# Linear attention with two gated layers behind it: projections in fp32 on half of TensorE's rows each, both heads' tails in one tile, and the first pairs laid out as a pipeline

**Profiler page.** The page is one execution under the profiler, slowest core; times in us unless marked ns, Lnnn a source line. Parts: engine busy times, 40 slices in busy tenths (PEclk is TensorE's granted clock), DMA queues, the critical chain, the costliest instruction groups (busy, mean ns, idle before and its releaser), DMA issues.

```text
span 1019.9 us, 12604 instructions
## 1 busy us (share of the span) xinstructions
PE 982.0 (96%) x4878; PEld 822.2 (81%) x4878; DVE 429.8 (42%) x767; ACT 412.3 (40%) x949; POOL 220.0 (22%) x226
## 2 busy tenths in 40 slices
PE   6777999999999999999999999999999999999998
PEld 5556788778888878888888998888888888888898
DVE  4566555575446564554322334223222422422332
ACT  3565456645445445453222465223222322322232
POOL 5353557552322233200000284000000000000000
PEclk8778999999999999999999999999999999999999
DMA  6411343221211212001000162000000100100010
GB/s 206 123 48 55 100 121 104 90 58 47 59 27 44 59 47 58 13 13 41 1 1 1 42 185 64 1 1 20 22 1 0 42 1 1 42 1 1 1 42 22
DMA packets 43036, 45.97 MB, mean 45 GB/s; under 512 B 21856, under 2 KB 24544, under 8 KB 42976
## 3 DMA queue, kind: packets, MB, share of 16 engines
q1 hardware_dynamic: 42672, 44.81, 14.6%
q10 hardware_dynamic: 304, 0.36, 0.1%
HBM read 40.44 MB, written 4.72 MB: 44 GB/s over the span
## 4 chain that ended last, share of the span: by engine, by line
PE 82%; DVE 9%; ACT 6%; issue 1%; POOL 1%; DMA 1%; ACTq 0%; DVEq 0%
PE acc L526 11%; PE acc L527 11%; PE acc L528 11%; PE hid L505 9%; PE hid L506 9%; PE hid L507 9%; PE att L464 4%; PE att L506 3%; PE att L507 3%; PE att L505 3%; PE acc L436 2%; DVE k_phi L752 2%; DVE row_max L729 2%; PE att L477 1%; PE att L450 1%; ACT k_phi L580 1%
## 5 line engine op out<-in xcount | busy, mean ns | idle before, releaser
L526 PE MATMUL acc<-g_hi,w_out_hi 128*128 128x512 f32 (+1 forms) x640 | 239.8, 375 | 1.0 <-DVE g_lo L781 0.6
L527 PE MATMUL acc<-g_lo,w_out_hi 128*128 128x512 f32 (+1 forms) x640 | 235.8, 368 | 0.0
L528 PE MATMUL acc<-g_hi,w_out_lo 128*128 128x512 f32 (+1 forms) x640 | 235.7, 368 | 0.0
L505 PE MATMUL hid<-x_hi,w_in_hi 128*128 128x512 f32 (+1 forms) x480 | 182.1, 379 | 5.9 <-DVE R L774 3.2
L506 PE MATMUL hid<-x_lo,w_in_hi 128*128 128x512 f32 (+1 forms) x480 | 179.8, 375 | 0.0
L507 PE MATMUL hid<-x_hi,w_in_lo 128*128 128x512 f32 (+1 forms) x480 | 179.2, 373 | 0.0
L781 DVE TENSOR_TENSOR g_lo<-R,g_hi 128x512 fp32r<-128x512 f32 (+1 forms) x160 | 109.7, 686 | 84.8 <-ACT g_hi L648 84.8
L526 PEld LDWEIGHTS acc<-g_hi,w_out_hi 128*128 128x128 f32 x640 | 120.8, 189 | 21.2 <-DVE g_lo L781 1.2
L528 PEld LDWEIGHTS acc<-g_hi,w_out_lo 128*128 128x128 f32 x640 | 120.7, 189 | 20.4
L648 ACT ACTIVATE g_hi<-R 128x512 fp32r<-128x512 f32 (+1 forms) x160 | 94.2, 589 | 105.8 <-DVE R L776 53.0
L527 PEld LDWEIGHTS acc<-g_lo,w_out_hi 128*128 128x128 f32 x640 | 120.9, 189 | 19.1
(11 more groups left out here) (122 smaller groups left out, 1302.4 us busy)
## 6 DMA issues: line engine op xcount, KB each, us to landing
X<-w_in SPq DMA_DIRECT2D x16, 256.0 KB, 2.6
X<-w_out SPq DMA_DIRECT2D x16, 256.0 KB, 3.1
out_t<-X SPq DMA_DIRECT2D x16, 256.0 KB, 2.4
k_cols<-k_t SPq DMA_DIRECT2D x14, 288.0 KB, 4.0
q_cols<-q_t SPq DMA_DIRECT2D x13, 288.0 KB, 3.8
rows<-q_n SPq DMA_DIRECT2D x14, 256.0 KB, 2.5
v_rows<-v_n SPq DMA_DIRECT2D x14, 256.0 KB, 3.3
rows<-k_n SPq DMA_DIRECT2D x11, 256.0 KB, 2.6
```

The source lines that it names most:

```text
L505: nc.tensor.matmul(bank, w_hi[0][:, at], x_hi[:, k, 0:t], start=(k == 0), stop=False)
L526: nc.tensor.matmul(bank, w_hi[1][:, at], g_hi[:, g, 0:t], start=(s == 0), stop=False)
L527: nc.tensor.matmul(bank, w_hi[1][:, at], g_lo[:, g, 0:t], start=False, stop=False)
L528: last = nc.tensor.matmul(bank, w_lo[1][:, at], g_hi[:, g, 0:t], start=False, stop=(s == J - 1))
```

**Starting point.**

- median of 3 runs: 1015.87 us (1012.71 to 1023.6)
- the profiled execution: 1021.68 us, span 1019.9 us
- busy over the span: PE 982.0, PEld 822.2, DVE 429.8, ACT 412.3, POOL 220.0 us
- busy in 40 to 60 us: PE 15.59, PEld 11.07, DVE 11.42, ACT 10.96, POOL 8.70 us of 20; granted clock 0.76
- busy in 200 to 300 us: PE 98.73, PEld 81.72, DVE 56.78, ACT 53.30, POOL 37.03 us of 100; granted clock 0.98

**Task.**

```python
batch, n_heads, seq, head_dim, n_features = 4, 8, 576, 64, 128
def phi(x):                                   # x = q or k times D**-0.25
    proj = einsum('bhsd,md->bhsm', x, omega)
    h = proj - sum(x * x, -1, keepdims=True) / 2
    h = h - max(h, -1, keepdims=True)
    return exp(h) / sqrt(m)
kv = einsum('bhsm,bhsd->bhmd', phi(k), v);  z = sum(phi(k), axis=2)
attn = einsum('bhsm,bhmd->bhsd', phi(q), kv) / (einsum('bhsm,bhm->bhs', phi(q), z) + 1e-6)
x = attn as 2304 tokens x 512                 # all in float32
h = x @ w_in;   x = (h * clip(h + 3, 0, 6) / 6) @ w_out      # 512 -> 2048 -> 512
h = x @ w_in2;  out = (h * sigmoid(1.702 * h)) @ w_out2      # 512 -> 2048 -> 512
```

**Change tried.** Projections are fp32 in all pairs. A head's projection uses its own 64 rows of TensorE (its half of the columns tile against a copy of omega in the same rows), the two heads issued in turn into two banks. The tails of both heads share one tile of 128 rows, for q and for k. The units of a pair are now `q`, `tail`, `k`, `turn0`, `turn1`, `kv`, `nd0`, `nd1`, one slot each, and the later pairs start at slot 5 instead of 3. The splits of columns and omega are gone. The lead's order on each engine is new, and the copies of its six first weight blocks go from ScalarE to GpSimd. The host lays out rows and values to match.

```diff
-PROJ = ("q0", "q1", "k0", "k1", "pt")
+
+UNITS = ("q", "tail", "k", "turn0", "turn1", "kv", "nd0", "nd1")
 LEAD = 5
-FIRST_SLOT = 3
-
-
-def build(nc, q_t, k_t, q_n, k_n, q_tail, k_tail, v_n, v_tail, omega_t, w_in, w_out, w_in2, w_out2, out):
+FIRST_SLOT = 5
...
         xt_a = [sb("q_cols", [P, S]), sb("k_cols", [P, S])]
-        xt_hi = [sb("q_cols_hi", [P, S], F32R), sb("k_cols_hi", [P, S], F32R)]
-        xt_lo = [sb("q_cols_lo", [P, S], F32R), sb("k_cols_lo", [P, S], F32R)]
-        omega_hi = sb("omega_hi", [P, 2 * FEAT], F32R)
-        omega_lo = sb("omega_lo", [P, 2 * FEAT], F32R)
-        rows_main = sb("rows", [P, NT, 2, D])
-        vn_a = sb("v_rows", [P, NT, 2, D + 1])
+        omega2 = sb("omega2", [P, FEAT])
+        rows_main = sb("rows", [P, GROUPS, D])
...
+        def projections(a):
+
+            return ("q", "k", "tail") if a < LEAD else ("q", "tail", "k")
+
+        def units_to(a, u):
+
+            return 3 * a + projections(a).index(u) + 1
+
+        def banks_to(a, u, h):
+
+            order = projections(a)
+            return 5 * a + sum(1 if w == "tail" else 2 for w in order[:order.index(u)]) + h + 1
+
+        def groups(t, u):
+
+            return t[:, :, 2 * ST] if u == "tail" else t[:, (KQ, KK)[u == "k"], 0:2 * ST]
+
...
+        def turn_of(a):
+
+            return (a + 1) % 3 if a < LEAD else 2
+
+        def proj_banks(a, u):
+            if a < LEAD:
+                if u == "tail":
+                    return (att[1],) if a == LEAD - 1 else (banks[4],)
+                return banks[0:2] if u == "q" else banks[2:4]
+            return (att[2],) if u == "tail" else (att[0], att[1])
+
+        def turn_bank(a, h):
+            return att[(turn_of(a) + h) % 3]
+
+        def kv_bank(a):
+            return att[(turn_of(a) + 2) % 3]
+
+        def nd_bank(a, half, h):
+            return att[(turn_of(a) + 2 * half + h) % 3]
+
...
-                if 0 <= at < 5 and a >= LEAD:
-                    units.append((a, PROJ[at]))
-                elif at == 5 and a >= LEAD:
-                    units.append((a, "turn"))
-                elif at == 6:
-                    units.append((a, "kv"))
-                elif at == 7:
-                    units.append((a, "nd0"))
-                elif at == 8:
-                    units.append((a, "nd1"))
+                if 0 <= at < SLOTS_A_PAIR:
+                    if a == LEAD - 1 and at == 3:
+                        units.append((a, "tail"))
+                    units.append((a, UNITS[at]))
             return units
...
-            def low_cols(a, kind):
-                pool.wait_ge(cols_hi_ready, 2 * (a - LEAD) + kind + 1)
-                nc.gpsimd.tensor_tensor(xt_lo[kind][:], xt_a[kind][:], xt_hi[kind][:].bitcast(F32),
-                                        ALU.subtract).then_inc(cols_ready, 1)
-
             def low_part(kind, j, raw, count):
...
+            def early_weights(j):
+                for r in (2 * j, 2 * j + 1):
+                    pool.wait_ge(load_w[r % W_SLOTS], 16 * (r // W_SLOTS + 1))
+                    nc.gpsimd.tensor_copy(w_hi[r % 2][:, j * 512:(j + 1) * 512], raw_1[r % W_SLOTS]).then_inc(w_hi_ready, 1)
+                low_weights(j)
+
             square_rows(0, KQ)
             nc.gpsimd.memset(ident[:], 0.0).then_inc(ident_zero, 1)
             pool.wait_ge(ident_zero, 1)
             nc.gpsimd.affine_select(out=ident[:], in_=ident[:], compare_op=ALU.not_equal, fill=1.0, base=0,
                                     pattern=[[-1, P]], channel_multiplier=1).then_inc(ident_ready, 1)
             square_rows(0, KK)
-            for a in (1, 2, 3):
+            square_rows(1, KQ)
+            square_rows(1, KK)
+            for a in (2, 3, 4):
                 square_rows(a, KQ)
                 square_rows(a, KK)
-                low_weights(a - 1)
-            square_rows(4, KQ)
-            square_rows(4, KK)
+                early_weights(a - 2)
             square_rows(LEAD, KQ)
...
             def projection(a, u):
-                bank = proj_bank(a, u)
-                if a < LEAD:
-                    if u in (0, 2):
-                        pe.wait_ge(load_cols[in_set_b(a)][u // 2], 16 * loads_in_set(a))
-                    if bank is att[1]:
-                        pe.wait_ge(den_ready, 4 * (a - 1) + 3)
-                    elif a > 0:
-                        pe.wait_ge(exp_done, 5 * (a - 1) + u + 1)
-                else:
-                    if u in (0, 2):
-                        pe.wait_ge(cols_ready, 2 * (a - LEAD) + u // 2 + 1)
-                    if u < 3:
-                        pe.wait_ge(den_ready, 4 * (a - 1) + 2 + u)
-                    else:
-                        pe.wait_ge(exp_done, 5 * a + u - 2)
-                for kind, t, col in row_tiles(u):
-                    n = P if t < ST else TAIL
-                    h, at = bank[0:n, col:col + 2 * FEAT], slice(t * P, t * P + n)
-                    if a < LEAD:
-                        last = nc.tensor.matmul(h, xt_of(a, kind)[:, at], omega2, start=True, stop=True)
-                    else:
-                        nc.tensor.matmul(h, xt_hi[kind][:, at], omega_hi[:], start=True, stop=False)
-                        nc.tensor.matmul(h, xt_hi[kind][:, at], omega_lo[:], start=False, stop=False)
-                        last = nc.tensor.matmul(h, xt_lo[kind][:, at], omega_hi[:], start=False, stop=True)
+
+                pe.wait_ge(load_cols[in_set_b(a)][KQ if u == "q" else KK], 16 * loads_in_set(a))
+                if a == LEAD - 1 and u == "tail" or a >= LEAD and u == "tail":
+                    pe.wait_ge(den_ready, 4 * (a - 1) + 4)
+                elif a >= LEAD and u == "q":
+                    pe.wait_ge(den_ready, 4 * (a - 1) + 3)
+                elif a >= LEAD:
+                    pe.wait_ge(exp_done, banks_to(a, "q", 1))
+                elif a > 0:
+                    pe.wait_ge(exp_done, banks_to(a - 1, u, 0 if u == "tail" else 1))
+                if u == "tail":
+                    bank = proj_banks(a, u)[0]
+                    for kind in (KQ, KK):
+                        for h in range(2):
+                            rows_h = slice(h * D, (h + 1) * D)
+                            last = nc.tensor.matmul(bank[rows_h, kind * FEAT:(kind + 1) * FEAT], xt_of(a, kind)[rows_h, ST * P:S],
+                                                    omega2[rows_h, :], start=True, stop=True)
+                else:
+                    kind = (KQ, KK)[u == "k"]
+                    for t in range(ST):
+                        for h in range(2):
+                            rows_h = slice(h * D, (h + 1) * D)
+                            last = nc.tensor.matmul(proj_banks(a, u)[h][:, t * FEAT:(t + 1) * FEAT],
+                                                    xt_of(a, kind)[rows_h, t * P:(t + 1) * P], omega2[rows_h, :], start=True, stop=True)
                 last.then_inc(proj_done, 1)
 
-            def turn(a):
-                q = phi_of(a, KQ)
-                pe.wait_ge(exp_done, 5 * a + (2 if a < LEAD else 4))
-                for h in range(2):
-                    if 0 < a < LEAD:
-                        pe.wait_ge(den_ready, 4 * (a - 1) + (4, 2)[h])
-                    for t in range(ST):
-                        last = nc.tensor.transpose(T_BANKS[h][:, t * P:(t + 1) * P], q[:, h, t * FEAT:(t + 1) * FEAT], ident[:])
-                    last.then_inc(turned, 1)
+            def turn(a, h):
+                pe.wait_ge(exp_done, banks_to(a, "q", h))
+                if 0 < a < LEAD:
+                    pe.wait_ge(den_ready, 4 * (a - 1) + 2 + h)
+                elif a >= LEAD:
+                    pe.wait_ge(exp_done, banks_to(a, "tail", 0) if h == 0 else banks_to(a, "k", 0))
+                for t in range(ST):
+                    last = nc.tensor.transpose(turn_bank(a, h)[:, t * P:(t + 1) * P], tile_of(a, KQ, h, t), ident[:])
+                last.then_inc(turned, 1)
 
             def key_values(a):
-                q, k, vn = phi_of(a, KQ), phi_of(a, KK), vn_of(a)
+                bank, vn = kv_bank(a), vn_of(a)
                 pe.wait_ge(exp_done, 5 * a + 5)
                 if 0 < a < LEAD:
-                    pe.wait_ge(den_ready, 4 * (a - 1) + 3)
+                    pe.wait_ge(den_ready, 4 * (a - 1) + 4)
+                nc.tensor.transpose(bank[:, 0:P], tile_of(a, KQ, 0, ST), ident[:])
+                pe.wait_ge(load_v[in_set_b(a)], 48 * loads_in_set(a))
+                sums = bank[:, P:P + 2 * (D + 1)]
+                nc.tensor.matmul(sums, tile_of(a, KK, 0, ST), vn[:, ST, :, :].rearrange("p h c -> p (h c)"), start=True, stop=False)
                 for h in range(2):
-                    nc.tensor.transpose(KV_BANK[:, h * TAIL:(h + 1) * TAIL], q[0:TAIL, h, ST * FEAT:NT * FEAT], ident[0:TAIL, 0:TAIL])
-                pe.wait_ge(load_v[in_set_b(a)], 32 * loads_in_set(a))
-                for h in range(2):
-                    for t in range(NT):
-                        n = P if t < ST else TAIL
```

(229 more changed lines are left out.)

125 lines of the change are left out of this document (61 added, 64 removed).

**Forecast.** The prediction took the lead to be bound by hand-offs between engines, and the rest by TensorE's own work. 1015.9 - 22 (lead) - 7 (later pairs) = 987, stated as 989 us, 8 in 10 between 968 and 1012.

**Outcome.** The kernel now needs 2.8% less time.

The changed kernel takes 989.5 us (median of 4 runs, 988.94 to 989.82) against 1018.26 us for the kernel before beside it; the ratio is 0.9717, with a 95% interval of 0.9661 to 0.9774.

A forecast was written before the change was run, and what follows sets the result against it.

The forecast's parts named there:

- The lead: bound by hand-offs between engines: First five pairs, worked almost in series: reordered issue and weight copies moved to GpSimd save about 19 us over four periods.
- start and end 3 more: Start and end of the lead: perhaps 3 us saved beyond the four periods.
- the 15 us of the forecast: Length of a lead period after the change; TensorE needs about 12 us if row halves overlap, otherwise about 16.
- TensorE's 15.6 busy us of 20: Lead, 40 to 60 us: no engine busy for more than 15.6 of 20 us, so no one engine bounds it.
- Projections of the later pairs: Eleven later pairs: 30 fp32r matmuls, 3.6 us a pair, become 40 fp32 records, 3.3 us with partial overlap.
- the columns halve: Lead projections: zeros no longer multiplied, so 20 records of 256 columns become 40 of 128.
- The 0.43 us that it took for a record of 256 columns: Lead projections before the change: about 0.43 us for each of 20 records.
- The sums lose two records: Key-value sums of the later pairs: two records fewer, 0.3 us saved a pair.
- 0.14 for the price of a record with few columns: Key-value sums before the change: a record with few columns cost 0.14 us, one of 128 columns 0.11 in transposes.
- 7 forecast: Eleven later pairs: projections and sums together save 0.6 us a pair, 7 us.
- the forecast's 22 us for the lead: Whole lead: about 19 us from four periods and perhaps 3 from its start and end.
- The other side: Half-row matmuls not overlapping and low clock: 44 us lost over eleven pairs, 17 saved in lead, about 1043 us; slower: 0.11.

**Why the prediction was right, and where its reasons were not.**

The forecast was 989 us, in a range of 968 to 1012; the kernel took 989.5 us. The sum came out, but its terms were not earned where it put them.

**The main cause.** TensorE's own attention work became shorter, and behind the first five pairs (the lead) TensorE is what bounds this kernel. It is busy for 40.0 us less (982.0 to 942.0), where the span fell by 32.3. Two parts of that are shown by runs of their own. First, the two heads' projections overlap on their halves of the rows: 16 records take 1.09 us, but 1.64 us when the heads' matmuls are issued one after the other, and the kernel then takes 1006.0 us, 0.9888 of the kernel before, instead of 0.9717. Second, the sums over keys and values no longer change between 128 and 64 rows: that edit alone, in the kernel before, gave 1007.5 us, 0.9889 of it, with 20 records in 2.38 us instead of 2.80 and without the falls of the granted clock to one half behind them. That 1.7% and 1.1% add up to the 2.8% of the whole is no proof that nothing else counts: 10.7 us of the first stand in a lead whose granted clock was 0.79 instead of 0.90.

**The lead: bound by hand-offs between engines, so that the new order saves about 19 us, and start and end 3 more.** The size held, in part by luck: the first output matmul, which ends the lead, came 20.2 us earlier (107.57 to 87.40 us), and in a second trace of the same kernel 14.8 us earlier; the periods of 14.8 and 14.0 us are the 15 us of the forecast. The reason is the step that failed. A better order hides idle time, and TensorE's idle time in the lead did not shrink: it was busy for 80.3 of 107.6 us before and for 59.3 of 87.4 us after, which leaves 27.3 and 28.2 us. With the order alone put back it was idle for 29.9 us there, and the kernel took 997.3 us, 0.9799 of before, 0.8% more than changed; with order, weight copies and the interleaving of the heads' matmuls all undone in the lead it took 999.4 us, 0.9801, also only 0.8%. So the order and the moved copies are worth about 8 us together, and undone together they cost no more than one alone.

With the lead's projections on full rows as well, 1002.3 us and 0.9852, a period of it was still 16.5 us where one of before was 19.8. In the chain of waits the stretch from the transposes to the second projection took 7.9 instead of 11.9 us (the numerators, the multiplications by the summed keys and values, gave 1.5 us of that back: 2.26 instead of 0.74). 2.8 of these 4.0 us are its two projections with the same 2048 columns each, 3.39 and 3.50 us before, 2.26 and 1.85 us there, at granted clocks of 0.52 and 0.53 before and 0.80 and 1.00 there. The forecast read TensorE's 15.6 busy us of 20 as room beside it; at a granted clock of 0.76 these busy microseconds were themselves part of what could shrink. Over the whole lead the granted clock was 0.81 before, which is about 41 us at one half, and 0.90 after, about 17 us; if TensorE was busy in all of these, that is 12 of the 21.0 us of busy time that went (an estimate from these clocks). What raised the clock stays open. It is not the row count of the sums: with the old kernel's sums on 128 rows the lead's clock was 0.79. It is not the new order by itself: with only the heads' matmuls issued one after the other it was 0.79 too. What the tails' new tile, the fewer steps and the changed end of the lead are worth, about 10.5 us between the old kernel with its sums altered (first output matmul at 105.8 us) and this last one (95.2 us), was not separated by a run.

**Projections of the later pairs: 3.3 us instead of 3.6, by partial overlap.** This held: 3.03 us for the units themselves and 0.33 us for the slower first matmul behind each of the three, 3.36 us a pair against 3.6. The overlap is real but not whole, 1.64 to 1.09 us for 16 records, a factor of 1.5. It is all that the half rows save. The forecast said that the columns halve, and they do not: 20 records of 256 columns and 40 of 128 are 5120 columns both. The 0.43 us that it took for a record of 256 columns was the price at half clock (granted clock 0.52 in the projection that it was read from). The Trainium skill, "TensorEngine Tiling (Array Packing)", Key Properties, says that different tiles of the array can run their weight loads and matmuls in parallel. The trace agrees for two row halves, with a factor of 1.5, where the table under "Theoretical Speedup" of the same page has up to 2.

**The sums lose two records, 0.3 us.** This term was mis-sized most. Transposes and sums, with the first matmul behind them, went from 3.27 to 2.13 us, 1.14 us a pair, 12.5 us over eleven pairs. The two records and the second transpose explain about 0.3 of it; most of the rest is the row count. Six changes between 128 and 64 rows are gone from this stretch of a pair. Four of them are shown by a run, with the old kernel's sums on 128 rows, to be worth 0.56 us, 0.14 us each; at that price the two around the tails' transposes are 0.28 us (an estimate). The row behind the forecast hinted at it: 20 records of 65 columns took 0.14 us each, although records of 128 columns took 0.11 us. The forecast took 0.14 for the price of a record with few columns. The columns stayed 65 and the price fell to 0.107 us. The same section of that Trainium skill page says that a change of tiling mode drains TensorE. The trace agrees that such a change costs time, 0.14 us each; that a drain is what takes it no row shows.

**Left out of the sum: the clock, and what ScalarE would do to TensorE.** Three falls of the granted clock to one half behind sums of later pairs, 1.7 us each, are absent from the changed kernel's first trace, 5.1 us; its second trace has one fall, behind a wait. The changed kernel's larger units put eight exponentials in one slot ahead of a block's gate, and in the first chunk two weight copies as well: TensorE's waits between 110 and 470 us grew from 5.7 to 11.7 us, those for gated blocks (blocks of the layer whose gate ScalarE and VectorE must finish first) from 3.2 to 9.9. So the later pairs' account is 2 to 3 us for projections, 12.5 for sums, 5.1 for the clock, less 6.0 for waits, about 14 us where 12.1 were measured and 7 forecast; and the forecast's 22 us for the lead were 20.2 in one trace and 14.8 in another. The errors had opposite signs, and that the total stands so near is luck in part.

**The other side,** half-row matmuls without overlap at 0.14 us each and a clock that stays low, about 1043 us, did not come: without overlap a record costs 0.102 us, and that kernel was still 0.9888 of before. Half-row matmuls did not hold the clock down behind the lead: between 110 and 530 us it never fell in the changed kernel's first trace. In the lead it differs from trace to trace. Over 0 to 110 us its mean was 0.81 in the kernel before, 0.92 in one trace of the changed kernel and 0.86 in another, and again 0.81 with the heads' matmuls one after the other.

**What to carry to other kernels.**

When a group of matmuls costs more per record than its columns account for, look at what changes inside the group: here tails on 64 rows between matmuls on 128 cost 1.1% of a kernel, and zero padding to 128 rows was cheaper than skipping the zeros. Half-row matmuls paid here with neighbours on different halves, writing different banks; issuing one head's matmuls after the other's instead cost 17 us. Before giving a gain to a new order, compare the busy engine's idle time before and after and ask whether it was at full clock, and test parts together as well as alone: the order and the weight copies of the lead looked like 0.8 and 0.9% alone, and undone together, with the heads' matmuls apart as well, they cost 0.8%.

**What the runs showed of the hardware that was not expected.**

- Changing between 128 and 64 rows cost about 0.14 us a change: 0.56 us for four of them in and behind 20 records (2.80 to 2.38 us, and 0.43 to 0.29 us for the first matmul behind), about 0.29 us for two put into the changed kernel's sums.
- Behind sums interrupted in this way the granted clock fell to one half in three of the eleven later pairs and stayed there for 3 to 4 us, though TensorE had no idle time in front of them. It fell behind none of the later pairs' sums in the eight traces with all sums on 128 rows, and behind none with one tail of two on 64. The seven falls that six of the traces of the changed kernel and its variants show between 110 and 530 us all begin within about 1 us of the end of a wait of 2.1 us for a gated block. Other such waits brought none, as both of those in the changed kernel's first trace. So the row changes are a likely cause of the old kernel's three falls, but only one trace of it shows them.
- The same program's lead differed by 5.3 us between two executions (first output matmul at 87.4 and 92.7 us), together with a granted clock of 0.91 against 0.57 over the same 20 us.
